# Second part: ScalarE makes the activations of the next pair between the two casts of the present one, and the squares behind them

**Trace summary.** How to read it: one execution, slowest core, us unless ns; L and a number is a source line. 1 busy time by engine, 2 the same in 40 slices (tenths; PEclk the granted TensorE clock), 3 DMA queues, 4 the chain that set the end, 5 groups by cost and what they waited for, 6 DMA issues and landing times.

```text
span 1220.5 us, 21081 instructions
## 1 busy us (share of the span) xinstructions
PE 1209.4 (99%) x7338; PEld 1133.0 (93%) x7338; DVE 744.5 (61%) x1235; ACT 704.3 (58%) x1288; POOL 182.9 (15%) x202
## 2 busy tenths in 40 slices
PE   8999999999999999999999999999999999999997
PEld 5679999999999999999999999999999999999997
DVE  4677444444445444544444357777787778787776
ACT  2366434443444434443344367887787788778776
POOL 6565111103312333123110000000000000000000
PEclk9999999999999999999999999999999999999999
DMA  9764000000110111102000060000000000000000
GB/s 280 249 213 165 14 13 15 13 0 21 52 52 2 50 52 52 43 9 82 0 0 1 1 240 3 18 18 18 1 17 17 0 17 17 17 0 17 18 18 18
DMA packets 25983, 55.84 MB, mean 46 GB/s; under 512 B 2256, under 2 KB 17744, under 8 KB 25040
## 3 DMA queue, kind: packets, MB, share of 16 engines
q1 hardware_dynamic: 25936, 55.24, 13.3%
HBM read 35.44 MB, written 19.79 MB: 45 GB/s over the span
## 4 chain that ended last, share of the span: by engine, by line
PE 91%; POOL 3%; issue 3%; DVE 1%; DMA 1%; ACT 1%; SPq 0%; DVEq 0%; POOLq 0%; ACTq 0%
PE bank L480 23%; PE bank L479 23%; PE bank L481 23%; PE bank L620 6%; PE bank L621 6%; PE bank L619 6%; PE bank L469 2%; POOL spec L1146 2%; DMA f<-filt 1%; POOL f L1139 1%; PE bank L617 1%; PE bank L458 0%; PE bank L448 0%; ACT right L783 0%; DVE right L1013 0%
## 5 line engine op out<-in xcount | busy, mean ns | idle before, releaser
L979 DVE TENSOR_TENSOR h<-bank,act 128x376 f32<-128x376 f32 x192 | 105.3, 549 | 294.8 <-PE bank L481 275.7
L677 ACT ACTIVATE act<-bank 128x376 f32<-128x376 f32 x192 | 93.1, 485 | 330.2 <-PE bank L481 329.9
L797 ACT CAST rt_hi<-right 128x750 fp32r<-128x750 f32 (+1 forms) x192 | 177.5, 931 | 81.1 <-DVE right L1020 49.5
L1028 DVE TENSOR_TENSOR rt_lo<-right,rt_hi 128x750 fp32r<-128x750 f32 (+1 forms) x192 | 204.6, 1071 | 25.5 <-ACT rt_hi L797 21.7
L620 PE MATMUL bank<-rt_lo,out_both 128*128 128x250 f32 (+1 forms) x588 | 164.7, 280 | 0.0
L621 PE MATMUL bank<-rt_hi,out_both 128*128 128x250 f32 (+1 forms) x588 | 163.9, 279 | 0.0
L619 PE MATMUL bank<-rt_hi,out_both 128*128 128x250 f32 (+1 forms) x552 | 154.4, 280 | 0.0
L480 PE MATMUL bank<-xn_lo,in_hi 128*128 128x500 f32 (+1 forms) x384 | 149.8, 390 | 0.0
L481 PE MATMUL bank<-xn_hi,in_lo 128*128 128x500 f32 (+1 forms) x384 | 149.4, 389 | 0.0
L479 PE MATMUL bank<-xn_hi,in_hi 128*128 128x500 f32 (+1 forms) x384 | 149.2, 388 | 0.0
L479 PE MATMUL bank<-xn_hi,gate_hi 128*128 128x376 f32 x384 | 131.3, 342 | 0.0
(11 more groups left out here) (116 smaller groups left out, 2339.5 us busy)
## 6 DMA issues: line engine op xcount, KB each, us to landing
out_both<-wrec SPq DMA_DIRECT2D x7, 896.0 KB, 6.4
x_ring<-x SPq DMA_DIRECT2D x16, 384.0 KB, 5.4
f<-filt SPq DMA_DIRECT2D x8, 768.0 KB, 11.0
by_j<-w_b SPq DMA_DIRECT2D x4, 1536.0 KB, 6.1
z_ring<-by_j SPq DMA_DIRECT2D x32, 192.0 KB, 2.8
out<-staged SPq DMA_DIRECT2D x20, 250.0 KB, 2.0
wrec<-prep_lo SPq DMA_DIRECT2D x8, 448.0 KB, 3.4
wrec<-prep_hi SPq DMA_DIRECT2D x8, 448.0 KB, 3.9
```

The source lines that it names most:

```text
L677: nc.scalar.activation(act[:, c % 2], bank[2 * (c % 2)][:, 0:TILE], ACT.Silu).then_inc(silu_done, 1)
L797: nc.scalar.copy(rt_hi[p % 2][:, a0:a1, 0:h], right[p % 2][:, a0 + 1:a1 + 1, 0:h]).then_inc((rh1_done, rh2_done)[part], 1)
L979: nc.vector.tensor_tensor(h[:, c % 2], bank[2 * (c % 2) + 1][:, 0:TILE], act[:, c % 2], ALU.mult).then_inc(hmul_done, 1)
L1028: op = nc.vector.tensor_tensor(rt_lo[p % 2][:, a0:a1, 0:h], right[p % 2][:, a0 + 1:a1 + 1, 0:h], rt_hi[p % 2][:, a0:a1, 0:h].bitcast(F32), ...
```

**Starting point.**

| what | before |
|---|---|
| median of 3 runs | 1223.59 us (1221.84 to 1223.72) |
| the profiled execution: its time / its span | 1222.48 us / 1220.5 us |
| PE busy over the span | 1209.4 us (99%) |
| DVE / ACT busy over the span | 744.5 us (61%) / 704.3 us (58%) |
| PE clock granted, mean | 0.998 |
| waits of PE and of its weight load, from 760 us to the end | 1.2 us and 1.4 us, one each, both for the low part (L1028) |

**Task.**

```python
def _moe2_ref(x, w_in, w_out, s, b):      # x 6016x256, w_in 256x2048, w_out 2048x256
    h = x @ w_in
    r = np.maximum(h, 0.0)
    g = s * (r * r) + b
    return (g @ w_out).astype(np.float32)
```

**Patch.** In each iteration p of the second part ScalarE's order was: cast part 0 and cast part 1 of pair p+1, `first_out` in the last iteration of a tile, two relus and two squares of pair p+2. It becomes: cast part 0 of pair p+1, `first_out`, two relus of pair p+2, cast part 1 of pair p+1, two squares of pair p+2. No instruction is added or taken away, and no other engine's program is touched.

```diff
+            def next_pair(t, p):
+
+                return (t, p) if p < PAIRS2 else (t + 1, p - PAIRS2)
...
             def body2(t, par, last):
                 for p in range(PAIRS2):
+                    turned, fetched = next_pair(t, p + 1), next_pair(t, p + 2)
                     if not last or p + 1 < PAIRS2:
-                        turn(t, p + 1)
+                        right_high(*turned, 0)
                     if p == PAIRS2 - 1:
                         first_out(t, par)
                     if not last or p + 2 < PAIRS2:
-                        fetch(t, p + 2)
+                        for e in range(2):
+                            relu(*fetched, e)
+                    if not last or p + 1 < PAIRS2:
+                        right_high(*turned, 1)
+                    if not last or p + 2 < PAIRS2:
+                        for e in range(2):
+                            square(*fetched, e)
                     if p == 0 and not is0(t):
                         scale(t - 1, 1 - par)
```

**Effect.** Slower: a run takes 0.55% more time than it did.

| what | before | after |
|---|---|---|
| median | 1222.8 us (1220.14 to 1223.72, 6 runs) | 1229.3 us (1227.02 to 1231.22, 6 runs) |
| ratio after to before, 95% interval | | 1.0055 (1.0039 to 1.007) |
| the profiled execution: its span | 1220.5 us | 1228.8 us |
| PE busy over the span | 1209.4 us | 1213.8 us |
| start of the first `project` to that of the last tile | 459.31 us | 465.34 us |

The new order costs 0.55%, or 6.5 us; by the interval of the ratio it is 4.8 to 8.6 us. In the profiled executions the second part, from its first `project` (the first L617 row) to the end of the span, grew from 500.16 to 507.88 us. The rest of the span's 8.3 us lies ahead of that point, where nothing was changed: the second part began at 720.34 us before and at 720.92 us after.

What follows compares the result with a forecast made beforehand. The prediction took TensorE to bound the second part. Each of eleven changes of tiles was to cost 0.65 + 0.1 = 0.75 us, 8.3 us in all: 1223.6 + 8.3 = 1231.9 us; it forecast 1231.0 us, between 1223.5 and 1238.0 us.

Steps and rivals of the forecast that it cites:

- TensorE bounds the second part, so a gain is hardly possible: Second part: TensorE's matmuls follow each other at full clock, waiting for data about once in some 460 us; faster 0.04.
- Nothing is lost inside a tile, since the low part still ends almost 2 us ahead of its use: Inside a tile: the second cast waits for the second relu, but its low part ends almost 2 us before `project`.
- The chain at the change of tiles: Change of tiles: second cast at about 926.4, `draw` at 928.65 (3.0 us later), next cast 933.0, its low part ends 935.35.
- The scaling keeps the delay for one more pair, then ScalarE has caught up: After a change of tiles: `scale` holds the delay at about 0.75 us for one more pair, then ScalarE has caught up.
- 0.2 us for the bank that the sixth drawing step frees: First pair's `project` after a change of tiles: the bank freed by the sixth `draw` step comes about 0.2 us late.
- 0.75 us for each change of tiles: TensorE's loss at each change of tiles: 0.65 us of wait for the late low part plus 0.1 for the semaphore.
- Eleven changes, 8.3 us: Second part: the loss over all eleven changes of tiles makes 8.3 us, taking 1223.6 to 1231.9 us.
- The rival, no loss at all because handovers are shorter: Handovers some tenths shorter, low part arrives within TensorE's run-ahead, time stays at 1224 us; chance of within 0.2%: 0.22.

**Why the prediction was right, and where its terms were off.**

The main cause of the 6.5 us: in the last iteration of a tile the copy-out of the first product, which waits for TensorE's last group of products, came to stand ahead of ScalarE's second cast. Its low part, the seven drawing steps and the mixes stand in one row on VectorE behind that cast, so in the tile traced, the change of tiles at about 930 us, all of them came 3.0 us later against TensorE, which then waited before the second pair of each of eleven tiles. Put back in that one iteration of eight, the old order gave 1222.52 against 1221.82 us (ratio 1.0006, 0.9995 to 1.0017). The new order in that iteration alone gave 465.36 us from the second part's first group of products to that of the last tile, as the whole change did (465.34, before 459.31). With only the copy-out moved behind the cast the kernel took 1222.23 us. With the drawing steps moved ahead of that cast's low part on VectorE, and ScalarE left as changed, the wait before the second pair went too (1226.09 us; a smaller one before the first pair came in its place), so the delay did reach TensorE through VectorE's order.

- **TensorE bounds the second part, so a gain is hardly possible.** Right. It was 99% busy before and after, and no variant was faster than the kernel before beyond its interval.
- **Nothing is lost inside a tile, since the low part still ends almost 2 us ahead of its use.** Right: from a tile's fifth pair on it ended 2.2 us ahead (0.33 us at the third pair and 1.56 us at the fourth, where the delay of the change of tiles was being made up), and with the old order put back in a tile's last iteration alone the tiles took 41.69 us, as before.
- **The chain at the change of tiles.** Right step by step. Counted against TensorE's first group of the tile, which shifted by 3.29 us, the prediction set the second cast at 926.4 (measured 926.36), the start of drawing at 928.65 (928.62), the next pair's cast at 933.0 (932.96) and the end of its low part at 935.35 (935.30).
- **The scaling keeps the delay for one more pair, then ScalarE has caught up.** Right: the second casts of the second and third pair stood 5.02 us apart, with the scaling of 1.49 us between them, in the iteration right behind that of the copy-out; those of the third and fourth pair stood 3.93 us apart. TensorE did not wait at the third pair.
- **0.2 us for the bank that the sixth drawing step frees.** Too high for most tiles, and not part of the sum: the matmul that writes this bank and its successor stood 0.26 us apart in one tile and 0.34 us in another, 0.23 before, so it cost 0.03 to 0.11 us; in three tiles the successor came 0.17 us later than before.
- **0.75 us for each change of tiles.** This is the term that was mis-sized. Measured were 0.51 to 0.61 us for most tiles and about 0.8 us for three (the second, third and twelfth, in which the last drawing steps stand 0.52 us apart instead of 0.45, as they did before the change, and the mixes come 0.3 us later). The lateness was counted at the weight load, and 0.1 us was added for a semaphore. The weight load did sit idle for 0.66 us, but the matmuls stood only 0.40 + 0.10 us further apart than before (0.62 against 0.22 us between the last matmul of one group and the first of the next, then 0.22 against 0.12 us), since a load normally starts 0.22 us ahead of its matmul. The low part ended at 938.59 and the load started at 938.64, so the handover, for which 0.1 us was added without a row that shows it, took 0.05 us here (0.13 us in front of the first pair, in the kernel with the drawing steps between the low parts). The Trainium skill says of this in "TensorE: Matmul & The Clock Gate", section "Step-by-step: what each phase is for", that weight loads are pulled ahead of matmuls in flight while matmuls stay in order; the trace agrees, with loads that start 0.22 us ahead of their matmul.
- **Eleven changes, 8.3 us.** The trace gives 6.9 us: 6.03 us up to the last tile's start, and from the last tile's start to the end 42.54 - 41.72 = 0.82 us more than in the kernel with the old order put back in a tile's last iteration.
- **The end of the program was left out of the sum.** The last two pairs have no hidden values left to make behind them, so nothing covers a late cast there. With the old order put back in a tile's last iteration 0.87 us was still lost between the last tile's start and the end (41.72 against 40.85 us): the cast of 1.03 us now stands between relus and squares of the last pair, and in the changed kernel its squares ended 2.8 us behind the first matmul that follows its hidden values, instead of 2.0 us. So the sum of 8.3 us came near the 7.7 us by which the second part grew partly because a term that was too large stood in for one that was missing, which is luck. The forecast itself, 1231.0 us, lay 1.7 us above the measured 1229.3 us.
- **The rival, no loss at all because handovers are shorter.** It fell: at that change of tiles the handover was 0.05 us shorter than forecast, against 0.6 us of lateness.

What can be said of the program order on ScalarE and VectorE in general, the Trainium skill has in "PSUM — Partial Sum Buffer", section "Engine vs sequencer instructions": their queues are strictly first in, first out. The trace agrees: in the changed kernel the cast whose inputs were long ready sat behind a copy that waited 2.39 us.

**What to carry to other kernels.**

Before an instruction is moved, look for the iteration in which its neighbour differs: here seven iterations took the new order without loss or gain, but for the end of the program, and the eighth, where one waiting copy came to stand ahead of the cast, made most of the 0.55% (6.9 of the 7.7 us by the traces). Put an instruction that waits for the bottleneck engine behind all that the bottleneck engine will need next, and follow what is queued behind the delayed result on the next engine. On a kernel whose bottleneck is 99% busy, count the new waits of that engine and of its weight loads, where they lie and how much of each its run-ahead hides; shares and the idle time of the other engines tell nothing.

**What the runs showed that was not expected.**

- A wait before a weight load costs TensorE less than its length: 0.66 us of idle at the load set the matmuls back by 0.50 us, since the load otherwise starts 0.22 us ahead of its matmul.
- The order inside a tile, which makes no difference to the time, does set how fast a delay is made up: a late chain advanced by 3.93 us from cast to cast with the relus between the casts (in a pair that holds neither the scaling nor the next tile's cast) and by 4.93 us with them behind, against about 5.2 us for a pair on TensorE. It shows only at the end of the program, where the kernel with the new order in a tile's last iteration alone needed 43.90 us from the last tile's start and the fully changed one 42.54 us.
- The start of the second part moved between 717.6 and 720.9 us in six executions whose code ahead of it is the same. That is half of the difference in question, so spans of single executions say little here; the stretch from the first group of products to that of the last tile agreed to 0.02 us between kernels that should agree (459.31 us in three, 465.34 and 465.36 us in two).
